# Clustered attention and two MLPs: three PSUM banks for the maxima and two for the scores

## What was changed

The number of banks for scores goes from three to two, that for maxima from two to three; the maxima then start at bank 2. The banks of the turned maxima (`ps_m`, banks 3 and 4) stay.

```diff
-    NS, NM, NP_ = 3, 2, 8
+    NS, NM, NP_ = 2, 3, 8
...
-        ps_max = [psum[:, 3 + i, 0:HALF] for i in range(NM)]
+        ps_max = [psum[:, NS + i, 0:HALF] for i in range(NM)]
         ps_m = psum[0:1, 3:5, 0:HALF]
```

## The computation

```python
mask = q_assign[:, :, :, None] == k_assign[:, :, None, :]   # nearest of 16 centroids
scores = scale * np.matmul(q, k.transpose(0, 1, 3, 2))
scores = np.where(mask, scores, -1000000000.0)
scores = scores - np.max(scores, axis=-1, keepdims=True)
attn = np.exp(scores)
attn = attn / (np.sum(attn, axis=-1, keepdims=True) + 1e-09)
return np.matmul(attn, v).astype(np.float32)
```

## Baseline

| what | value |
|---|---|
| median of 3 runs | 801.28 us (801.07 to 801.39) |
| profiled execution, own time | 801.0 us |
| profiled execution, span | 799.2 us |
| TensorE matmul (PE) busy | 784.5 us, 98% |
| VectorE (DVE) busy | 515.1 us, 64% |
| ScalarE (ACT) busy | 342.9 us, 43% |
| GpSimd (POOL) busy | 205.2 us, 26% |
| chain of waits, share of PE | 95% |
| maxima products (L957) | 192, 381 ns each |
| score products (L931, L934) | 2 x 192, 347 and 343 ns each |
| reductions of maxima (L659) | 192, 557 ns each |
| exponentials (L443) | 192, 485 ns each |

### One profiled run, no edit

How to read it: one execution, slowest core, us unless ns; L and a number is a source line. 1 busy time by engine, 2 the same in 40 slices (tenths; PEclk the granted TensorE clock), 3 DMA queues, 4 the chain that set the end, 5 groups by cost and what they waited for, 6 DMA issues and landing times.

```text
span 799.2 us, 11694 instructions
## 1 busy us (share of the span) xinstructions
PE 784.5 (98%) x3789; PEld 607.8 (76%) x3789; DVE 515.1 (64%) x892; ACT 342.9 (43%) x593; POOL 205.2 (26%) x151
## 2 busy tenths in 40 slices
PE   6899999999999999999999999999999999999998
PEld 4666666666657888888888888888888888888886
DVE  6587777777576455577776454577776554666665
ACT  5566776777564232333334222243324222233322
POOL 4489999999952000000000100000000000000000
PEclk9899999999999999999999999999999999999999
DMA  4434534433314322132234323122224323123321
GB/s 150 110 95 115 127 93 119 139 81 101 105 56 133 115 82 91 54 105 86 99 105 172 118 79 105 52 101 85 105 98 164 120 79 118 52 80 106 105 79 66
DMA packets 38216, 80.84 MB, mean 101 GB/s; under 512 B 6376, under 2 KB 10472, under 8 KB 38176
## 3 DMA queue, kind: packets, MB, share of 16 engines
q1 hardware_dynamic: 37408, 79.27, 31.0%
q10 hardware_dynamic: 768, 1.08, 0.4%
HBM read 62.98 MB, written 3.15 MB: 83 GB/s over the span
## 4 chain that ended last, share of the span: by engine, by line
PE 95%; ACT 2%; DVE 2%; issue 1%; DMA 0%; ACTq 0%; SPq 0%; DVEq 0%
PE psum L1127 8%; PE psum L1133 8%; PE psum L1128 8%; PE psum L967 8%; PE psum L957 6%; PE psum L1145 5%; PE psum L1160 5%; PE psum L1161 5%; PE psum L1146 5%; PE psum L1151 5%; PE psum L1173 5%; PE psum L1099 4%; PE psum L1100 4%; PE psum L934 4%; PE psum L931 4%; PE psum L1113 4%
## 5 line engine op out<-in xcount | busy, mean ns | idle before, releaser
L659 DVE TENSOR_REDUCE m_half<-psum 128x1 f32<-128x384 f32 x192 | 104.5, 557 | 53.0 <-PE psum L957 52.4
L1127 PE MATMUL psum<-x_hi,q 128*128 128x512 f32 x288 | 112.3, 390 | 0.8 <-DVE k L735 0.8
L443 ACT ACTIVATE p_all<-psum 128x384 f32<-128x384 f32 x192 | 87.5, 485 | 58.4 <-PE psum L934 56.0
L1128 PE MATMUL psum<-x_hi,k 128*128 128x512 f32 x288 | 112.1, 389 | 0.0
L365 POOL TENSOR_TENSOR acc<-acc,p_all 128x768 f32<-128x768 f32 x60 | 109.9, 1831 | 7.4 <-ACT p_all L443 3.2
L850 DVE TENSOR_TENSOR acc<-p_all,psum 128x512 f32<-128x512 f32 x36 | 24.7, 687 | 128.0 <-ACT p_all L576 128.0
L505 ACT ACTIVATE q<-raw 128x512 fp32r<-128x512 f32 x84 | 53.1, 632 | 109.4 <-PE psum L1173 68.6
L576 ACT ACTIVATE p_all<-psum 128x512 f32<-128x512 f32 x36 | 21.6, 599 | 161.6 <-PE psum L1133 161.6
L874 DVE TENSOR_TENSOR acc<-p_all 128x512 f32<-128x512 f32 x48 | 33.2, 692 | 69.3 <-ACT p_all L601 69.3
L1133 PE MATMUL psum<-x_lo,q 128*128 128x512 f32 x288 | 77.0, 389 | 0.0
L735 DVE TENSOR_TENSOR k<-raw,q 128x512 fp32r<-128x512 f32 (+1 forms) x84 | 76.7, 913 | 0.3 <-ACT q L499 0.3
(11 more groups left out here) (140 smaller groups left out, 1474.7 us busy)
## 6 DMA issues: line engine op xcount, KB each, us to landing
raw<-w_dram SPq DMA_DIRECT2D x132, 256.0 KB, 2.9
raw<-w_dram SPq DMA_DIRECT2D x36, 512.0 KB, 3.5
raw<-qk_dram SPq DMA_DIRECT2D x8, 768.0 KB, 4.6
vv<-v_dram SPq DMA_DIRECT2D x8, 384.0 KB, 3.3
q<-lo SPq DMA_DIRECT2D x8, 384.0 KB
x_t<-x_h SPq DMA_DIRECT2D x32, 96.0 KB, 2.2
k<-lo SPq DMA_DIRECT2D x8, 378.0 KB
k<-k SPq DMA_DIRECT2D x7, 384.0 KB, 3.5
```

The source lines that it names most:

```text
L443: s.activation(p_of(h, kt)[:, HALF * e:HALF * e + HALF], psum[:, n % NS, 0:HALF], ACT.Exp, scale=SCALE).then_inc(exped, 1)
L659: d.tensor_reduce(m_half[:, w // 2, w % 2:w % 2 + 1], ps_max[w % NM], AX.X, ALU.max).then_inc(max_taken, 1)
L1127: t.matmul(bank, wi_hi[par][:, q], x_hi[:, c, :], start=(c == 0), stop=False)
L1128: t.matmul(bank, wi_lo[par][:, q], x_hi[:, c, :], start=False, stop=False)
```

## Expected

TensorE was taken to set the pace, so added waits lengthen the kernel almost one for one: 0.4 + 0.26 - 0.15 = 0.5 us a head, 16 heads, 8 us, giving 809.0 us, range 804.5 to 812.5 us.

## On the chip

The edit cost 0.87% of the run time.

The changed kernel takes 808.05 us (median of 4 runs, 807.62 to 811.49) against 801.34 us before (median of 4 runs, 801.07 to 802.17): a ratio of 1.0087, 95% interval 1.0075 to 1.0099. It is slower by about 6.7 us. The profiled execution took 807.63 us, its span is 805.8 us (799.2 us before).

What follows compares the result with a forecast made beforehand.

Steps and rivals of the forecast that it cites:

- 0.4 us a head: Key tiles 3 and 4, no maxima between: third and fourth score pairs move from 127.01 and 127.37 to about 127.27 and 127.77 us.
- 0.13 us on each of the other two stretches: Bursts with maxima between: the third score pair moves from 122.58 to about 122.7 us, 0.13 us, twice a head.
- The sum: Per head: 0.4 + 0.26 of added score waits less 0.15 from maxima = 0.5 us; 16 heads, 8 us.
- 0.12 us from an exponential's end to the next product: Hand-over from ScalarE to TensorE, some 0.12 us, used to place the delayed third and fourth score pairs.
- the mis-sized term: Score pairs' wait for the exponential two before, in the burst without maxima (key tiles 3 and 4): 0.4 us a head.
- 0.26 us of waiting for scores: Bursts with maxima between: score pairs wait for the exponential two before, 0.13 us twice a head.
- 0.15 us given back by the maxima: Maxima no longer wait for the reduction two before: about 0.05 us per long burst, up to 0.1 us at a held weight load.
- the third maxima bank give its gain in every head: The removed wait of maximum products for the reduction two before was put at 0.15 us in each head.
- nearly all of the loss on the path to the end: End of kernel: of the 8 us, nearly all delays the end, since products after the attention wait for the last head.

## Review

### Why the prediction was right, and where a size was off

**Main cause.** A score pair is the two products of TensorE that fill one score bank, which ScalarE's exponential then empties. With two score banks a pair may start only when the exponential two before it has ended, with three when that three before has. TensorE sets the pace, so this wait lengthens each head: 13.48 us in place of 12.82 us, 0.66 us for each of the 12 heads from the third to the 14th. It is shown by a run that kept all banks as they were and altered only this wait from three to two exponentials back: its heads took 13.46 us and the kernel 811.15 us, a ratio of 1.0105 (1.0088 to 1.0122). A rival, that the third bank for maxima does harm by moving the reductions, fell: two banks for the scores with two left for the maxima gave the same 13.46 us a head.

**Which stretch.** A head's score pairs come in three stretches. The prediction put 0.4 us a head on the two score pairs at the end of a head, which have no maxima between them (slots 3 and 4), and 0.13 us on each of the other two stretches. In the first of these the starts of the pairs were right: the fourth pair comes 1.63 us after the first (128.03 to 129.66 us) in place of 1.24 us (126.13 to 127.37 us), 0.39 us later. That is partly luck. The sum had 0.12 us from an exponential's end to the next product, a figure that no run shows; with exponentials of 0.49 us from 128.59 us and two of them in 1.02 us, the waiting weight loads at 129.13 and 129.66 us start about 0.05 us after the ends. The exponentials in turn end 0.03 and 0.06 us later behind the first pair than the sum had them, and the two errors nearly cancel.

The stretch grew by more than the starts, from 1.87 to 2.37 us. What the sum left out is 0.1 us behind the last wait: a score pair that has waited starts its second product 0.28 us after its first, where 0.18 us is usual. The wait stands ahead of the first weight load and holds those behind it as well. That is the mis-sized term: 0.4 forecast, 0.50 measured. The Trainium skill, "TensorE: Matmul & The Clock Gate", section "Step-by-step: what each phase is for", says that TensorE pulls weight loads ahead of running products; the trace agrees, since a weight load normally starts 0.18 us ahead of its product and after a wait only 0.01 us ahead. With one pair given the third bank back, this stretch fell to 1.88 us and the kernel to 802.38 us, a ratio of 1.0002 (0.9992 to 1.0013) in place of 1.0087: 6.8 us of the loss came back.

**The other stretches.** Forecast were 0.26 us of waiting for scores less 0.15 us given back by the maxima, net 0.11 us a head; measured is 0.12 + 0.10 = 0.22 us. Two steps were wrong here. The third bank for maxima gives nothing back to a head: with two score banks it makes no difference whether the maxima have two banks or three (13.46 and 13.48 us), and with two the profile names no wait of a maximum for a reduction behind the first head. That the score pairs' own waits already space the maxima enough is the likely reason; it was not tried by itself. And the score wait does not cost what the sum had it cost. The third pair of slots 1 and 2 was to start 0.13 us later; it starts 1.38 us after the stretch's first maximum in place of 1.37 us, and the 0.10 us is again lost between its two products (0.28 in place of 0.18 us). So the size came out near for another reason. Whether a third bank for maxima would help heads that keep three score banks was not tried: eight banks do not hold it.

**What offset it.** 16 heads at 0.66 us would be 10.6 us; the spans differ by 6.6 us. Three parts make up the difference. The first is the start. The prediction had the third maxima bank give its gain in every head; it gives it once, in the first head's twelve maxima, where no scores lie between them and TensorE used to wait for the reduction two before. The turn of this head's row maxima, with which its maxima end, starts at 23.10 us in place of 24.66 us. Three banks for the first head's maxima alone, with all else as before, brought the kernel to 799.71 us, a ratio of 0.9970 (0.9957 to 0.9982). The second is the clock. From the first turn to that of head 2 the changed kernel took 0.26 us less (25.85 us) and not 1.3 us more. TensorE's granted clock between 22 and 40 us was 0.91 after and 0.81 before, which over 18 us is, as an estimate, 1.8 us of full-speed time; with two banks for each and a clock of 0.81 the same part took 27.20 us, 1.09 us more than before. The third is the end. The prediction had nearly all of the loss on the path to the end, as the MLP waits for the last head. The last head did take 0.66 us longer to its last products with V, but the MLP's first product, which before had stood waiting 0.78 us for VectorE, then followed 0.86 us sooner, so this loss is hidden.

So 809.0 us for a measured 808.05 us is near partly because errors cancel: 0.66 and not 0.5 us a head, against a gain of some 3 us at the start that was not foreseen as such (the earlier first turn and the clock behind it) and about 0.9 us hidden at the end.

### What to carry to other kernels

Count the time round a buffer, not the busy time of its readers: product, exponential, hand-over and the next weight load here come to about 1.1 us (128.03 to 129.14 us) for one use of a bank, and where TensorE would be back at it after 0.88 us (126.13 to 127.01 us before) it waits, though ScalarE is busy for under half the span. Look for the stretch with the least other work between two uses of a buffer, since it sets most of what the missing bank costs: two score banks by themselves cost 8 to 9 us (810.30 and 811.15 against 802.26 us), and giving one pair of twelve a third bank took back 6.8 us. Count also what stands behind the wait in its engine's order, here 0.1 us for the next product. And a bank may be worth something in one phase only: three banks for the first head's maxima, before any score needs them, gain 0.3% by themselves.

### What the runs showed of the hardware that was not expected

After the first turn of row maxima, TensorE runs for some microseconds at the lower of its two levels (1.2 and 2.4 GHz): the granted clock is 0.50 between 30 and 34 us in the kernel before and between 26 and 28 us in the changed one, and product starts are 0.32 us apart there and 0.18 us later on, for the same 384 columns. Ahead of it the engine had stood idle for 0.85 us before the turn and 1.09 us after it. How long the low level lasts differs between executions. The windows view of 22 to 40 us of the kernel before, and then of the changed one; the granted clock is the third number from the end.

```profile
22.00:40.00 18.00, 15.48 (x83) 10.74 (x83) 9.75 (x20) 10.89 (x19) 8.99 (x6) 0.81 0.38 105
```

```profile
22.00:40.00 18.00, 15.42 (x90) 11.02 (x89) 10.00 (x22) 12.10 (x22) 10.54 (x7) 0.91 0.42 116
```

It was 0.72 with three banks for the first head's maxima alone, in the view shown there. Runs of one kernel differ in their clock too: the changed kernel took 807.6 us twice with a granted clock of 0.997 over the run, and 811.5 us with 0.994. Whether the slower run lost its time in this stretch is not shown, since there is no trace of it. What decides the clock was not tried; differences of a microsecond or two between single profiled executions here say little.
